# Score matmuls on rounded halves, two positions after the transposes, in a fused linear-attention and two-layer FFN kernel

## What was changed

From unit 16 on the scores are computed as three rounded float32 matmuls of 256 columns in place of two float32 ones of 128: ScalarE copies keys and receptances of both heads rounded into `split`, with zeros beside each head's receptances, and VectorE subtracts those copies from `ps_t` to give the rests (`turned_lower`). The scores move to the second position after the transposes, or to the first where the next unit begins two positions later; the outputs follow one position after the scores. The list `places` sets where the units begin: of the gaps between two of them 33 are two positions, 44 three and 2 four (before: 53, 18 and 8 of four or more). On GpSimd `finish_bonus(5)` stands ahead of `split_weights(10)`, with `scale(6)` and the start of chunk 6; thirds of `split_weights(0)` are threaded between other work. The loads of chunk 6 and some stores of `y1` change their order.

```diff
@@ -104,10 +104,13 @@
         hid = sb("hid", [P, 2, TB])
         y_stage = sb("y_stage", [P, KC, TB])
         raw = sb("raw", [P, RING, 3 * DM])
-        dec = sb("dec", [P, 2 * 2 * H * HP + RING * 2 * P])
+        dec = sb("dec", [P, 2 * 2 * H * HP + 2 * 2 * P])
         r_dec = dec[:, 0:2 * H * HP].rearrange("p (a h d) -> p a h d", a=2, h=H)
         k_dec = dec[:, 2 * H * HP:4 * H * HP].rearrange("p (a h d) -> p a h d", a=2, h=H)
-        kT = dec[:, 4 * H * HP:].rearrange("p (a e t) -> p a e t", a=RING, e=2)
+        kT = dec[:, 4 * H * HP:].rearrange("p (a e t) -> p a e t", a=2, e=2)
+
+        split = sb("split", [P, 2, 3 * P], f32r)
+        k_split, r_split = split[:, :, 0:P], split[:, :, P:3 * P]
         r_fac = sb("r_fac", [P, DM])
         k_fac = sb("k_fac", [P, DM])
         u_all = sb("u_all", [P, DM])
...
@@ -256,25 +261,25 @@
 
 
 
-        begins = {}
-        for j in range(NB1 - 1):
-            first = LEAD if j == 0 else FIRST[j + 1] // P * PAIRS
-            last = FIRST[j + 2] // P * PAIRS
-            for n, a in enumerate(range(first, last)):
-                begins[2 + n * 28 // (last - first) if j == 0 else 3 * NF * j + n * 32 // (last - first)] = a
+        begins, scored = {}, {}
+        places = [2 + n * 29 // 9 for n in range(10)] + [34 + n * 101 // 37 for n in range(38)] + [138 + n * 33 // 15 for n in range(16)] + [174 + n * 34 // 15 for n in range(16)]
+        for n, at in enumerate(places):
+            begins[at] = LEAD + n
+            scored[at + min(2, (places + [999])[n + 1] - at - 1)] = LEAD + n
+        outputs_begin = {at + 1: a for at, a in scored.items()}
 
         def turns_at(at):
             return begins.get(at)
 
-        def begun(at, later):
-
-            return begins.get(at - later - 1) if at - later - 1 < 3 * NF - 3 else begins.get(at - later)
-
         def scores_at(at):
-            return begun(at, 1)
+            return scored.get(at)
+
+        def lower_at(at):
+
+            return scored.get(at + 1)
 
         def outputs_at(at):
-            return begun(at, 2)
+            return outputs_begin.get(at)
 
         def chunk_after(a):
 
@@ -327,6 +332,13 @@
             if a % 2:
                 return ps_v[:, 0:2 * D]
             return acc[2 if a < PAIRS else 1][:, DM:DM + 2 * D]
+
+        def turned_half(src, e):
+            return src[e * HP:(e + 1) * HP, 0:2 * P].rearrange("p (c t) -> p c t", c=2)
+
+        def split_half(lower, e):
+
+            return split[:, lower, :].rearrange("p (c t) -> p c t", c=3)[e * HP:(e + 1) * HP, 0:2 + e:1 + e, :]
 
         def output_bank(c):
             return acc[1 + c] if c < 2 else ps_y
@@ -507,16 +519,15 @@
             load_weights(4)
             load_chunk(5)
             for m in range(5, NF):
+                if m == 8:
+                    load_chunk(6)
                 load_weights(m)
-            load_chunk(6)
             load_part(0)
             for c in range(5, NC):
                 j = block_of(c) - 1
                 i = 2 * (c - 6)
                 if c + 2 < NC:
                     load_chunk(c + 2)
-                if c * P == FIRST[j + 1]:
-                    store_y1(j - 1)
                 if c >= 6:
                     if (i + 2) % 4 == 0 and i + 2 < NPREP:
                         load_part((i + 2) // 4)
@@ -527,6 +538,8 @@
                         store_part(n)
                         if n >= NPREP:
                             load_rows(n - NPREP + 2)
+                if c * P == FIRST[j + 1]:
+                    store_y1(j - 1)
             sp.wait_ge(xs_turned, NC)
             sp.dma_start(y[0:1, :], w.rearrange("(a h) d -> a (h d)", a=1)).then_inc(row_in, 16)
             load_input(0)
@@ -643,15 +656,14 @@
                     pool.wait_ge(xs_done, c)
                 pool.tensor_tensor(stat[:, 1:2], stat[:, 0:1], stat[:, 3:4], ALU.pow).then_inc(rstd_done, 1)
 
+            def split_third(m, n):
+                cols = slice(n * DM, (n + 1) * DM)
+                return pool.tensor_tensor(w_lo[:, m, cols], stage_of(m)[:, cols], w_hi[:, m, cols].bitcast(f32), ALU.subtract)
+
             def split_weights(m):
-                if m:
-                    pool.wait_ge(whi_done, m)
-                else:
-                    pool.wait_ge(whi_first, 3)
+                pool.wait_ge(whi_done, m)
                 for n in range(3):
-                    cols = slice(n * DM, (n + 1) * DM)
-                    last = pool.tensor_tensor(w_lo[:, m % NF, cols], stage_of(m)[:, cols], w_hi[:, m % NF, cols].bitcast(f32),
-                                              ALU.subtract)
+                    last = split_third(m, n)
                 last.then_inc(wlo_pool, 1)
 
             def part_sums(i):
@@ -752,13 +764,17 @@
             scale(3)
             norm_factor(1)
             finish_bonus(2)
-            split_weights(0)
             start_bonus(3)
             weigh_bonus(3)
+            pool.wait_ge(whi_first, 3)
+            split_third(0, 0)
             norm_factor(2)
+            pool.wait_ge(xs_done, 3)
+            split_third(0, 1)
+            split_third(0, 2).then_inc(wlo_pool, 1)
             finish_bonus(3)
-            pool.wait_ge(xs_done, 3)
             scale(4)
+            pool.wait_ge(wlo_dve, 1)
             norm_factor(3)
             split_weights(2)
             start_bonus(4)
@@ -768,24 +784,29 @@
             scale(5)
             split_weights(6)
             norm_factor(4)
-            split_weights(8)
             start_bonus(5)
             weigh_bonus(5)
+            split_weights(8)
+            finish_bonus(5)
+            scale(6)
             split_weights(10)
-            for c in range(5, NC):
+            norm_factor(5)
+            start_bonus(6)
+            weigh_bonus(6)
+            part_sums(0)
+            part_sums(1)
+            for c in range(6, NC):
                 i = 2 * (c - 6)
-                if c > 5:
+                if c > 6:
                     start_bonus(c)
                     weigh_bonus(c)
-                if c >= 6:
-                    part_lo(i)
+                part_lo(i)
                 if c < NC - 1:
                     scale(c + 1)
                 if i + 2 < NPREP:
                     part_sums(i + 2)
                 finish_bonus(c)
-                if c >= 6:
-                    part_lo(i + 1)
+                part_lo(i + 1)
                 norm_factor(c)
                 if i + 3 < NPREP:
                     part_sums(i + 3)
@@ -859,11 +880,21 @@
                 act.wait_ge(turned, a + 1)
                 if a >= RING:
                     act.wait_ge(unit_done, a - RING + 1)
+                if a > LEAD:
+                    act.wait_ge(scores_done, a)
+                elif a >= 2:
+                    act.wait_ge(scores_done, a - 1)
                 src = unit_bank(a)
-                for e in range(2):
-                    rows = slice(e * HP, (e + 1) * HP)
-                    act.copy(kT[rows, a % RING, e, :], src[rows, 0:P])
-                act.copy(rT[:, a % RING, :], src[:, P:2 * P]).then_inc(turned_read, 1)
+                if a < LEAD:
+                    for e in range(2):
+                        rows = slice(e * HP, (e + 1) * HP)
+                        act.copy(kT[rows, a % 2, e, :], src[rows, 0:P])
+                    act.copy(rT[:, a % RING, :], src[:, P:2 * P]).then_inc(turned_read, 1)
+                else:
+                    act.copy(rT[:, a % RING, :], src[:, P:2 * P])
+                    for e in range(2):
+                        last = act.copy(split_half(0, e), turned_half(src, e))
+                    last.then_inc(turned_read, 1)
 
             def carry_state(a):
                 pair = a % PAIRS
@@ -1113,6 +1144,10 @@
             dve.memset(zero[:, :], 0.0).then_inc(zeroed, 1)
             dve.memset(one[:, :], 1.0)
             dve.wait_ge(zeroed, 1)
+            for e in range(2):
+                rows = slice(e * HP, (e + 1) * HP)
+                dve.tensor_copy(r_split[rows, :, (1 - e) * P:(2 - e) * P],
+                                zero[rows, 0:1].unsqueeze(2).broadcast_to([HP, 2, P])).then_inc(padded, 1)
             dve.tensor_copy(h_hi[:, 0, 0:P], zero[:, 0:1].broadcast_to([P, P])).then_inc(zeroed, 1)
             dve.wait_ge(w_in[0], 16)
             dve.wait_ge(w_in[1], 16)
@@ -1151,6 +1186,14 @@
                     dve.wait_ge(unit_done, a - 1)
                 dve.tensor_tensor(scoreT[:, a % 2, :, :], unit_bank(a)[:, 2 * P:4 * P].rearrange("p (e t) -> p e t", e=2),
                                   mask.unsqueeze(1).broadcast_to([P, 2, P]), ALU.mult).then_inc(masked, 1)
+
+            def turned_lower(a):
+
+                dve.wait_ge(turned_read, a + 1)
+                for e in range(2):
+                    last = dve.tensor_tensor(split_half(1, e), turned_half(unit_bank(a), e), split_half(0, e).bitcast(f32),
+                                             ALU.subtract)
+                last.then_inc(turned_lo, 1)
 
```

(25 more changed lines are left out.)

## What the kernel has to compute

```python
for t in range(S):                                   # B, H, S, D = 4, 8, 768, 48
    cur = einsum('bhd,bhe->bhde', u * k[:, :, t], v[:, :, t])
    y[:, :, t] = einsum('bhd,bhde->bhe', r[:, :, t], state + cur)
    state = w * state + einsum('bhd,bhe->bhde', k[:, :, t], v[:, :, t])
x = y as (3072 tokens, 384)
x = rms_norm(x) * rms_g                              # first layer, 384 -> 1536 -> 384
x = (silu(x @ w_gate) * (x @ w_val)) @ w_out
out = (sigmoid(x @ w2_gate) * (x @ w2_val)) @ w2_out # second layer, same sizes
```

## The kernel as it stood

| what | value |
|---|---|
| time, three runs | 1023.54 us (1023.28 to 1025.24) |
| profiled execution: time, span | 1022.89 us, 1021.0 us |
| granted TensorE clock, whole span; from 100 to 110 us | 0.997; 0.83 |
| busy share PE, DVE, ACT, POOL | 99%, 59%, 48%, 47% |
| PE busy and DVE busy, 390 to 460 us (512-token blocks) | 70.00 and 33.47 of 70 us |
| PE busy and DVE busy, 90 to 100 us | 7.61 and 2.93 of 10 us |
| chain that ended last | 95% on PE |
| score matmuls `ps_t<-rT,dec` | 172 of 128 columns (two records each) |
| mask `scoreT<-ps_t,cst`, DVE, 128x256 | 423 ns each |
| `xh<-ps_x`, ACT, 128x384; `dec<-ps_t`, ACT, 64x128; `rT<-ps_t`, ACT, 128x128 | 480, 260, 266 ns |
| 8 rounded warm-up matmuls of 48 and 128 columns, half clock | first starts at 2.95 us, what follows them at 4.69 us |
| longest wait of PE in the span | 2.4 us, `ps_v` for DVE `hid` L1212 |

### Its profile

One profiled execution on the slowest core, in us unless ns is written; L12 is line 12 of the kernel. 1 busy time (PEld: TensorE's weight loads), 2 busy tenths in 40 slices (PEclk: granted clock), 3 DMA queues, 4 the chain that ended last, 5 costly groups with the idle time before them and its releaser, 6 DMA issues.

```text
span 1021.0 us, 17685 instructions
## 1 busy us (share of the span) xinstructions
PE 1009.7 (99%) x5956; PEld 961.7 (94%) x5956; DVE 607.0 (59%) x1197; ACT 488.8 (48%) x1215; POOL 480.9 (47%) x595
## 2 busy tenths in 40 slices
PE   9998999999999999999999999999999999999998
PEld 8898999999999988888888889999999999999998
DVE  7754555454455444444544637668666866686665
ACT  6643334433444433343433427557555755575552
POOL 6635455455477555454322812626262635262222
PEclk9999999999999999999999999999999999999999
DMA  8435132323243222222114267755755575556531
GB/s 197 103 116 115 46 104 65 91 81 95 79 104 109 83 88 81 87 72 86 57 47 147 86 246 221 278 183 156 229 177 162 156 247 161 156 155 204 160 101 49
DMA packets 129888, 132.28 MB, mean 130 GB/s; under 512 B 80129, under 2 KB 100482, under 8 KB 129282
## 3 DMA queue, kind: packets, MB, share of 16 engines
q1 hardware_dynamic: 128546, 130.90, 42.8%
q10 hardware_dynamic: 1248, 0.20, 0.1%
HBM read 101.19 MB, written 29.88 MB: 128 GB/s over the span
## 4 chain that ended last, share of the span: by engine, by line
PE 95%; issue 1%; DVE 1%; POOL 1%; ACT 0%; DVEq 0%; POOLq 0%; ACTq 0%
PE ps_v L1521 14%; PE acc L1557 14%; PE ps_g L1521 14%; PE acc L1628 5%; PE acc L1629 5%; PE acc L1627 5%; PE ps_t L1477 4%; PE ps_y L1499 3%; PE ps_x L1605 2%; PE ps_x L1606 2%; PE ps_x L1607 2%; PE ps_y L1606 2%; PE ps_y L1607 2%; PE ps_y L1605 2%; PE ps_y L1504 2%
## 5 line engine op out<-in xcount | busy, mean ns | idle before, releaser
L737 POOL TENSOR_TENSOR xh<-stage,xh 128x384 fp32r<-128x384 f32 x96 | 98.6, 1048 | 200.5 <-ACT xh L971 199.2
L1521 PE MATMUL ps_v<-xh,arena 128*128 128x384 f32 (+1 forms) x756 | 169.0, 367 | 2.4 <-DVE hid L1212 2.4
L1557 PE MATMUL acc<-xh,arena 128*128 128x384 f32 (+1 forms) x756 | 169.7, 367 | 0.0
L1521 PE MATMUL ps_g<-xh,arena 128*128 128x384 f32 (+1 forms) x756 | 168.1, 366 | 1.0 <-DVE hid L1206 1.0
L1521 PEld LDWEIGHTS ps_v<-xh,arena 128*128 128x128 f32 x756 | 133.1, 189 | 14.1 <-DVE hid L1212 2.7
L1521 PEld LDWEIGHTS ps_g<-xh,arena 128*128 128x128 f32 x756 | 132.7, 188 | 13.0 <-issue 1.5
L1557 PEld LDWEIGHTS acc<-xh,arena 128*128 128x128 f32 x756 | 133.1, 189 | 11.5 <-DVE xh L1217 0.4
L865 ACT COPY dec<-ps_t 64x128 f32<-64x128 f32 x172 | 44.6, 259 | 149.8 <-PE ps_t L1472 148.7
L907 ACT CAST xh<-hid 128x384 fp32r<-128x384 f32 (+1 forms) x84 | 47.0, 559 | 119.9 <-DVE hid L1212 117.8
L1628 PE MATMUL acc<-arena,xh 128*128 128x384 f32 x276 | 92.2, 334 | 0.0
L1627 PE MATMUL acc<-arena,xh 128*128 128x384 f32 x276 | 92.2, 334 | 0.0
(11 more groups left out here) (258 smaller groups left out, 2386.3 us busy)
## 6 DMA issues: line engine op xcount, KB each, us to landing
arena<-w_parts SPq DMA_DIRECT2D x160, 384.0 KB, 3.5
w_parts<-xh SPq DMA_DIRECT2D x24, 512.0 KB, 2.6
raw<-in_r SPq DMA_DIRECT2D x24, 192.0 KB, 2.8
raw<-in_v SPq DMA_DIRECT2D x24, 192.0 KB, 3.4
w_down<-xh SPq DMA_DIRECT2D x12, 384.0 KB, 2.6
dec<-y SPq DMA_DIRECT2D x4, 1152.0 KB, 8.8
arena<-w_down SPq DMA_DIRECT2D x4, 1152.0 KB, 7.7
out<-raw SPq DMA_DIRECT2D x24, 192.0 KB, 3.8
```

The lines of the kernel that those rows point to most:

```text
L737: pool.tensor_tensor(h_part(p, u, 1), sig[:, u, :], h_part(p, u, 0).bitcast(f32), ALU.subtract).then_inc(hlo2_done, 1)
L1521: last = pe.matmul(out_ap, lhs, rhs, start=(done == 0), stop=(done == total - 1))
L1557: last = pe.matmul(acc[m][:, 0:tokens(n)], x, z, start=(f == 0 and e == 0), stop=(f == NF - 1 and e == 2), skip_group_check=True)
```

## On the chip

The kernel now needs 2.1% more time.

The changed kernel takes 1045.2 us (median of 4 runs, 1043.24 to 1046.61) against 1023.41 us of the kernel before on the same chip: ratio 1.021, 95% interval 1.0196 to 1.0225. It is 21.8 us slower. (In the first block the kernel before already had its scores two positions after the transposes; one position is right for the other blocks.) Its profiled execution has a span of 1043.2 us at a mean granted clock of 0.996, so the clock as a whole explains little of it.

What follows compares the result with a forecast made beforehand. TensorE was taken to bound the kernel throughout, busy 99% of the span. Terms: 19 us less and 12 us more, so 7 us faster; predicted 1016.5 us, 8 times in 10 between 1008 and 1025.

Steps and rivals of the forecast that it cites:

- new waits: TensorE before scores one position after transposes: about 0.25 us for 20 wide units, 0.6 for 13 narrow, 12 us together.
- the rounded form: Scores as three rounded matmuls, about 0.35 us: saves 0.23 us for 32 wide-block units, about 0.1 for 48: 12 us.
- the new schedule: Outputs and transposes sharing positions in narrow blocks save 3 us; the first block's wait and clock dip going saves 4 us.
- which units wait: At the 33 gaps of two positions, scores still follow one position after the transposes, so those units wait.
- The sum of durations: Copies start 0.3 us after transposes, need about 1.0, two subtractions 0.85: scores ready 2.3 to 2.4 us after position began.
- The strongest way to the slower side: ScalarE or VectorE still at a sigmoid or state update when copies are due; ends near 1030 us; slower had chance 0.20.
- the short gaps: The 33 gaps of two positions; on the slower side each costs 0.5 us more and the clock dips behind the waits.
- switch cost of 0.2: Position before scores takes about 2.15 us where nine 512-column matmuls are 1.92, so switching to float32 costs some 0.2 more.
- The saving on merged positions: In narrow blocks outputs and transposes now mostly share a position, which saves another switch, 3 us.
- The wait of the first block: First block's 2.4 us wait behind a late bonus sum, and the clock dip after, go with the sixth chunk's bonus earlier: 4 us.

## Looking back

### Why the prediction was wrong

Forecast was a gain of 7 us, made of 19 us saved and 12 us of new waits; measured was a loss of 21.8 us. Of the 29 us between them, 14 are the new waits (26 us with what follows them, in place of 12), 7 the rounded form (4.6 us saved in place of 12) and 7 the new schedule (nothing net in place of 7).

**The main cause.** The rounded scores need the subtraction of the copies on VectorE between the transposes and the first score matmul, and TensorE waits for it: 24.1 us in front of the scores of 80 units, against next to nothing before. With the subtraction left out and all else in place the kernel took 1019.01 us; with plain float32 scores on the same schedule 1023.64 us; with both the rounding and the subtraction 1045.2 us. The rival, that the new positions and the new orders on GpSimd and SyncE carry the loss, falls with the second of these numbers; that three rounded matmuls are dearer on TensorE falls with the first.

**The step that failed: which units wait.** It was argued that only the 33 units whose scores follow one position after the transposes would wait (13 in the narrow blocks of 384 tokens, 20 in the wide ones of 512), 12 us in sum, and that two positions are enough for the others. The one-position units did wait 13.6 us, near the forecast in sum but partly by luck: 0.57 us for most in the narrow blocks where 0.6 was forecast, under 0.1 in the wide ones where 0.25 was, and the difference made up by three of 1.94 us and one of 1.05, which the queue described next had caused. And the 47 units with two positions waited 10.5 us more, all of it in 13 of them, where zero was put. The sum of durations (0.3 us to the first copy, 1.0 for the copies, 0.85 for the subtractions; 0.28, 0.90 and 0.85 in the timeline of one unit) was right and would end well inside two positions. What it left out is the queue. VectorE takes its instructions in their order, and the subtraction stood behind a silu product or an input's split that itself waited for ScalarE, which ran the new copies first. For one such unit the trace shows VectorE idle for 0.94 us with the subtraction's inputs ready. Putting the subtraction ahead of those instructions, with no work removed, gave 1035.39 us, 10 us less, and took the waits of the units turned at a value position (the second of a step's three) from 5.4 to 0.1 us. The strongest way to the slower side had been named as ScalarE or VectorE still being at other work when the copies are due; it was priced at the short gaps alone and given one chance in five.

**What the rounded form saves was put at 12 us; it is 4.6 us.** The difference of 1023.64 us with plain and 1019.01 us with rounded scores, neither with a subtraction, shows its size, 0.06 us for each of 80 units; in the wide blocks the traces have 0.09 where 0.23 was forecast. The three matmuls take 0.118 us each where they do not wait, 0.35 in all, as forecast; that figure came from warm-ups of 48 and 128 columns, so that it fits 256 is in part luck. The float32 form was overpriced: a position of nine matmuls of 512 columns was taken as 1.92 us, at 0.213 us each, which no row shows, and the 2.15 us that the trace showed as a switch cost of 0.2. The trace has 0.227 us a matmul and 2.04 us a position with no float32 near, so the switch costs 0.1 us. It falls on the stretch after float32 work, so the one between transposes and scores, from which it was read, keeps it. The saving on merged positions, put at 3 us, is smaller too: 19 fewer stretches in narrow blocks follow outputs or transposes, at 0.09 us each 1.7 us.

**The wait of the first block.** VectorE's wait of 5.8 us for the sixth chunk's bonus did go, as forecast: with plain float32 scores on the new schedule TensorE is busy for all of 60 to 120 us, at a granted clock of 1.00. In the changed kernel another wait took its place. A subtraction stood behind the split of a layer input and a weight split of 1.35 us, TensorE was busy for 2.31 of the 4 us from 74 us on, and the granted clock was 0.67 from 80 to 85 us.

**A term that was missing.** SyncE reaches the store of a block before the block is there. It stood 19 us at one store, and TensorE later waited 3.6 us. With these stores one chunk later the kernel took 1040.16 us, 5 us less, so the wait is SyncE's queue. In the kernel before SyncE stood at the same stores too, up to 16.8 us and 13.4 at this one, and TensorE did not feel it. Whether the new positions or the new order in that queue made the difference was not separated. The wait is also in the kernel with plain scores, 3.9 us with a granted clock of 0.66 for 5 us behind it. By these two rows it hides there an estimated 5.6 us that the new schedule gains; no run has plain scores with the stores moved.

By these runs the parts are, against the time before: nothing net for the new schedule with its SyncE wait in it, 4.6 us off for the rounded matmuls, 26 us on for the subtraction and what waits for it. The traces of the kernels with and without the subtractions divide the 26 us: 24.1 us of waiting in front of scores; 3.1 us because in 39 units the three score matmuls took 0.08 us longer after a wait; and 1.6 us of lower clock behind the wait near 78 us. Against that stand waits that are longer without the subtractions, by 0.8 us behind SyncE and 0.7 for the mask. The sum is 27 and not 26, so these parts are an estimate.

### What to carry to other kernels

Adding a step on a helper engine between two pieces of TensorE work is not priced by its duration. Look at what stands ahead of it in that engine's queue, and what that in turn waits for: an instruction with ready inputs, placed behind one that waits, starts when the other does. When such a step is cheap to move, place it ahead of instructions that wait for work which was itself just delayed. And when units move forward in time, check every queue ordered by chunk number, the DMA queue above all, for an instruction that now waits longer for its input, and what stands behind it.

### What the runs showed of the hardware

A rounded float32 matmul of 384 columns was issued every 0.173 us, one of 512 every 0.227 and one of 256 every 0.118, all at full clock. The Trainium skill, page TensorE: Matmul & The Clock Gate, section Back-to-back issue gap, gives a gap of columns divided by 2.4 GHz plus 2.5 ns for a single warm matmul, and for 512 columns less than that in a stream; an estimate by its formula is 0.216 us for 512 columns and 0.109 for 256. The trace is 0.01 us above both, and does not bear out the shorter gap in a stream for this type.

On VectorE and ScalarE an instruction that was ready did not pass one that waited: the subtraction did not start in the 0.94 us in which VectorE stood idle, and the sigmoid of a gate whose last matmul had started by 158.7 us ran at 161.36, behind copies that ScalarE had waited 2.28 us for. The Trainium skill, page Perfetto Trace Analysis, section DVE / Act Engine Instruction, draws an instruction as passing through a wait queue, where it stays until its semaphores are met, and then through an execution FIFO; the timelines agree with that, the 0.94 us and 1.84 us of idle VectorE being time at that wait.

The granted clock fell behind two of the new waits. Windows of the changed kernel (us, then busy time of PE, PEld, DVE, ACT, POOL with counts, granted clock, DMA share, GB/s):

```profile
74.00:78.00 4.00, 2.31 (x14) 1.99 (x12) 2.71 (x5) 2.64 (x6) 1.24 (x1) 1.00 0.00 1
78.00:80.00 2.00, 1.51 (x9) 1.55 (x10) 1.78 (x5) 0.00 (x0) 2.00 (x3) 0.97 0.56 166
80.00:85.00 5.00, 5.00 (x24) 5.00 (x24) 2.51 (x5) 1.72 (x5) 3.44 (x4) 0.67 0.56 170
...
296.00:300.00 4.00, 0.76 (x5) 0.44 (x3) 0.80 (x1) 1.72 (x5) 2.94 (x8) 1.00 0.18 70
300.00:305.00 5.00, 4.36 (x17) 3.88 (x18) 4.58 (x11) 2.09 (x6) 4.01 (x7) 0.68 0.65 155
```

Between full and half speed, 0.67 over 5 us is about 3.3 us at 1.2 GHz and the rest at 2.4 GHz, so each dip cost 1.6 us beside the wait ahead of it. The many waits of 0.4 to 0.6 us left no such mark, nor did the three of 1.94 us: the granted clock is 1.00 in the 5 us behind each.
